# Attention rounds and dispatch jobs in a new order, and seven early weight loads issued in later rounds

## The diff under test

The queue becomes a fixed agenda: a job's round and place are written down, five places a round, so that the steps of one batch's dispatch stand in different rounds. On VectorE the sums and reciprocals of pair r - 1 (`sum_both`, before `normalise`) move to the head of round r, and the transposes `turn_local(r - 1)` from the end of the round to the middle. On GpSimd the multiplication by these reciprocals goes ahead of the pooling of q and k of pair r + 1. The zeroing of `hidT` moves from GpSimd to ScalarE. The seven early units are issued in rounds 4, 7, 10, 12, 13, 14 and 15. The matmuls between the leftover jobs become four of 512 columns in bf16.

```diff
--- before.py
+++ after.py
@@ -37,14 +37,15 @@
 NG = E * NCH
 assert FT * D == UNIT and sum(n for _, n in CHUNKS) == TT
 
-NQK, NVW, NVR, NQP, NVP, NSM, NPL, NPT, WARM = 2, 2, 2, 2, 3, 3, 2, 2, 2
+NQK, NVW, NVR, NQP, NVP, NSM, NPL, NPT, WARM = 2, 2, 2, 2, 3, 3, 2, 2, 4
 V_LAG, MIX_LAG = 2, 3
 FILL_FIRST, FILL_EARLY = 10, 6
 ROUNDS = PAIRS + MIX_LAG
 LOCAL, POOLED, MIXED, SHARED = 0, (1, 2), (3, 4), (5, 6, 7)
 UP_AT = 2 * SQ
-PLACES = 4
+PLACES = 5
 SOFT, RING = 2 * E, 7
+LOAD_AT = (4, 7, 10, 12, 13, 14, 15)
 UNIT_SLOT = [2, 3, 4, 5, 6, 0, 1, 7, 8, 9] + [2, 3, 4, 5, 6, 7] + [u % 2 for u in range(SOFT)]
 FIRST_TURN = E - TILES // 4
 ITERATIONS = 8
@@ -75,31 +76,35 @@
 def attention_plan():
 
 
-    queue, places, takers = [], {}, []
-
-    def take(place):
-        if queue:
-            job = queue.pop(0)
-            places[place] = job
-            takers.append(job)
-            if job[0] == "total":
-                queue.extend((kind, job[1]) for kind in ("max", "spread", "slots", "weights"))
-
+    agenda = {}
+    for b0 in range(B):
+        i = PPB * b0 + PPB - 1
+        r0 = i + MIX_LAG
+        for r, n, job in ((r0, 1, ("part", b0, 0)), (r0, 2, ("part", b0, 1)), (r0, 3, ("total", b0)),
+                          (r0 + 1, 2, ("max", b0)), (r0 + 2, 0, ("spread", b0)), (r0 + 2, 3, ("slots", b0)),
+                          (r0 + 3, 2, ("weights", b0))):
+            agenda[r, n] = job
+        for late, first, second in ((1, (r0 + 1, 0), (r0 + 1, 1)), (2, (r0 + 3, 0), (r0 + 3, 1)),
+                                    (3, (r0 + 3, 3), (r0 + 3, 4)), (4, (r0 + 4, 0), (r0 + 4, 4))):
+            j = i if late == 1 else i + late - 1
+            if j < PAIRS:
+                agenda[first], agenda[second] = ("x", j, 0), ("x", j, 1)
+    for i in range(PPB - 1):
+        for half in range(2):
+            agenda[i + MIX_LAG, half] = ("x", i, half)
+    places, takers = {}, []
     for r in range(ROUNDS):
         if 0 <= r - V_LAG < PAIRS:
             takers.extend([("pooled", r - V_LAG, hd) for hd in range(2)])
-        take((r, 0))
-        i = r - MIX_LAG
-        if 0 <= i < PAIRS:
-            if i % PPB == PPB - 1:
-                queue.extend([("part", i // PPB, 0), ("part", i // PPB, 1), ("total", i // PPB)])
-            queue.extend([("x", i, 0), ("x", i, 1)])
-        for n in range(1, PLACES):
-            take((r, n))
-    rest = []
-    while queue:
-        take(("rest", len(rest)))
-        rest.append(("rest", len(rest)))
+        for n in range(PLACES):
+            if (r, n) in agenda:
+                places[r, n] = agenda[r, n]
+                takers.append(agenda[r, n])
+    b0, i = B - 1, PAIRS - 1
+    late = [("x", i, 0), ("max", b0), ("x", i, 1), ("spread", b0), ("slots", b0), ("weights", b0)]
+    rest = [("rest", n) for n in range(len(late))]
+    places.update(zip(rest, late))
+    takers.extend(late)
     return places, rest, {job: n for n, job in enumerate(takers)}, takers
 
 
@@ -486,16 +491,13 @@
 
         pool_qk(0)
         for r in range(PAIRS + 1):
+            if r:
+                normalise_local(r - 1)
             if r + 1 < PAIRS:
                 pool_qk(r + 1)
-            if r:
-                normalise_local(r - 1)
             if r < PAIRS:
                 pool_v(r)
 
-        on.wait_ge(d_pe, (B - 1, "slots"))
-        on.wait_ge(d_dve, (B - 1, "total"))
-        e.memset(hidT[:, :, :, :], 0.0).then_inc(hid_zero.sem, 1)
         on.wait_ge(c_dve, "rec")
         for g in range(TILES // 4):
             if g >= 3:
@@ -622,18 +624,21 @@
             job((r, 1))
             if r < PAIRS:
                 exps_pooled(r)
-            if r % 2 and loads < RING:
+            if r in LOAD_AT:
                 e.dma_start(slots[UNIT_SLOT[loads]], wts_d[loads, :, :]).then_inc(unit_in[UNIT_SLOT[loads]].sem, 16)
                 loads += 1
             job((r, 2))
             if 0 < r <= PAIRS:
                 normalise_pooled(r - 1)
             job((r, 3))
+            job((r, 4))
         for place in rest:
             job(place)
 
         on.wait_ge(d_pe, (B - 1, "slots"))
         on.wait_ge(d_dve, (B - 1, "total"))
+        e.activation(hidT[:, :, :, :].rearrange("p e f s -> p (e f s)"),
+                     ones[:, 0:1].broadcast_to([P, E * FT * SLOTS]), ACT.Copy, scale=0.0).then_inc(hid_zero.sem, 1)
 
         def up_copy(e_):
             on.wait_ge(up_done, (e_, 0))
@@ -740,7 +745,7 @@
             e.tensor_scalar(pooled_stat[:, n, 0, :], pooled_stat[:, n, 0, :], -SCALE / POOL ** 2, None,
                             ALU.mult).then_inc(dmax.sem, 1)
 
-        def normalise(i):
+        def sum_both(i):
             n = i % NSM
             on.wait_ge(lexp, i)
             e.tensor_reduce(local_stat[:, n, 1, :], pl[:, i % NPL, :, :], AX.X, ALU.add).then_inc(soft.sem, 1)
@@ -839,6 +844,8 @@
         on.wait_ge(mask_in, "mask")
         e.tensor_copy(mask_b[:, :], mask[:, :]).then_inc(mask_made.sem, 1)
         for r in range(ROUNDS):
+            if 0 <= r - 1 < PAIRS:
+                sum_both(r - 1)
             if 0 <= r - MIX_LAG:
                 combine(r - MIX_LAG)
             if r < PAIRS:
@@ -848,11 +855,10 @@
                 max_pooled(r)
             job((r, 1))
             if 0 <= r - 1 < PAIRS:
-                normalise(r - 1)
+                turn_local(r - 1)
             job((r, 2))
             job((r, 3))
-            if 0 <= r - 1 < PAIRS:
-                turn_local(r - 1)
+            job((r, 4))
         for place in rest:
             job(place)
 
@@ -1057,9 +1063,8 @@
                 got.then_inc(turned.sem, 1)
 
         def keep_warm():
-            on.wait_ge(ones_set, "ones")
             for _ in range(WARM):
-                e.matmul(bank[LOCAL][:, 0:P], ones[:, :], ones[:, :], start=True, stop=True)
+                fill(bank[LOCAL], BANK)
 
         def values(i):
             on.wait_ge(vwin_in[i % NVW], i)
```

## The program it belongs to

```python
B, H, S, D = 4, 8, 576, 64                      # pooled attention plus a local band
out_d = sm_attn(mean4(q), mean4(k), mean4(v))   # softmax attention on 144 pooled positions
out_local = softmax(where(|i-j| < 4, q @ k.T / 8, -1e9)) @ v
x = (repeat(out_d, 4) + out_local)              # as 2304 rows of 512
# soft mixture, 8 experts of 4 slots
logits = x @ phi                                # 2304 x 32
d = softmax(logits, axis=0)                     # dispatch, over all rows
c = softmax(logits, axis=1)                     # combine
slot_out[e] = relu((d.T @ x)[e] @ w1[e]) @ w2[e]
x = c @ slot_out
# dense mixture, 8 experts on all 2304 rows
P = exp(x @ w_gate - max); 8 times: rows, then columns normalised
out = sum over e of P[:, e] * (relu(x @ w1[e]) @ w2[e])
```

## The kernel as it stood

| | before |
|---|---|
| time, median of 3 | 1147.75 us |
| profiled execution | 1150.4 us, span 1148.6 us |
| PE / DVE / ACT / POOL busy | 1086.2 / 495.7 / 353.2 / 219.6 us |
| last chain, share of the span | PE 83%, DVE 2%, ACT 1% |
| scores of pairs 0 to 15 start | 7.2 to 142.8 us |
| last rounds and jobs end, experts begin | 183.8 us |

### Profiler output for the unedited kernel

How to read it: one execution, slowest core, us unless ns; L and a number is a source line. 1 busy time by engine, 2 the same in 40 slices (tenths; PEclk the granted TensorE clock), 3 DMA queues, 4 the chain that set the end, 5 groups by cost and what they waited for, 6 DMA issues and landing times.

```text
span 1148.6 us, 14955 instructions
## 1 busy us (share of the span) xinstructions
PE 1086.2 (95%) x6235; PEld 854.7 (74%) x6235; DVE 495.7 (43%) x866; ACT 353.2 (31%) x740; POOL 219.6 (19%) x175
## 2 busy tenths in 40 slices
PE   6777878979999999999999999999999999999998
PEld 4556553457888888888888888888888888888887
DVE  4667653366334433433353335333533353335331
ACT  4536541242223222322232323232422132214210
POOL 4666511150112011201120112020202021102000
PEclk7789787979999999999999999999999999999999
DMA  8889836922010101100220022001100120000111
GB/s 240 228 253 259 248 121 274 423 76 74 1 74 3 71 1 74 41 33 1 74 74 1 1 74 74 1 1 74 74 1 10 64 74 1 1 1 28 46 39 53
DMA packets 16498, 93.49 MB, mean 81 GB/s; under 512 B 2352, under 2 KB 2736, under 8 KB 12336
## 3 DMA queue, kind: packets, MB, share of 16 engines
q1 hardware_dynamic: 15424, 77.86, 20.0%
q10 hardware_dynamic: 1008, 14.68, 3.6%
HBM read 87.82 MB, written 4.72 MB: 81 GB/s over the span
## 4 chain that ended last, share of the span: by engine, by line
PE 83%; DVE 2%; ACT 1%; issue 0%; DVEq 0%
PE banks L1290 23%; PE banks L1292 23%; PE banks L1291 23%; PE banks L1266 6%; PE banks L1195 1%; PE banks L1256 1%; PE banks L1257 1%; PE banks L1173 1%; PE banks L1185 1%; PE banks L1229 0%; PE banks L1062 0%; PE banks L1126 0%; DVE h_lo L982 0%; DVE hid_sum L889 0%; PE banks L1161 0%
## 5 line engine op out<-in xcount | busy, mean ns | idle before, releaser
L1290 PE MATMUL banks<-w_hi,h_hi 128*128 128x512 f32 x1152 | 455.3, 395 | 1.4 <-DVE acc L972 1.4
L1292 PE MATMUL banks<-w_hi,h_lo 128*128 128x512 f32 x1152 | 452.0, 392 | 0.0
L1291 PE MATMUL banks<-w_lo,h_hi 128*128 128x512 f32 x1152 | 449.4, 390 | 0.0
L956 DVE SCALAR_TENSOR_TENSOR h_lo<-banks,h_hi 128x512 fp32r<-128x512 f32 (+1 forms) x320 | 203.8, 638 | 486.8 <-ACT h_hi L691 486.8
L691 ACT ACTIVATE h_hi<-banks 128x512 fp32r<-128x512 f32 (+1 forms) x320 | 177.7, 555 | 590.4 <-PE banks L1266 590.4
L1292 PEld LDWEIGHTS banks<-w_hi,h_lo 128*128 128x128 f32 x1152 | 216.3, 188 | 51.8
L1290 PEld LDWEIGHTS banks<-w_hi,h_hi 128*128 128x128 f32 x1152 | 216.7, 188 | 48.2 <-DVE acc L972 1.9
L1291 PEld LDWEIGHTS banks<-w_lo,h_hi 128*128 128x128 f32 x1152 | 216.7, 188 | 47.7
L514 POOL TENSOR_TENSOR w_lo<-ring,w_hi 128x2048 fp32r<-128x2048 f32 x15 | 69.1, 4609 | 446.5 <-ACT w_hi L666 446.5
L1266 PE MATMUL banks<-cT,tst 128*128 128x512 f32 (+1 forms) x320 | 120.1, 377 | 1.3 <-DVE h_lo L956 1.2
L521 POOL TENSOR_TENSOR w_lo<-ring,w_hi 128x512 fp32r<-128x512 f32 x36 | 54.6, 1541 | 258.4 <-ACT w_hi L682 258.0
(11 more groups left out here) (144 smaller groups left out, 657.7 us busy)
## 6 DMA issues: line engine op xcount, KB each, us to landing
ring<-in_wts SPq DMA_DIRECT2D x25, 2048.0 KB, 7.7
ring<-in_wts ACTq DMA_DIRECT2D x7, 2048.0 KB, 12.5
vwin<-in_vwin SPq DMA_DIRECT2D x16, 384.0 KB, 7.5
qk<-in_q SPq DMA_DIRECT2D x16, 288.0 KB, 5.6
qk<-in_k SPq DMA_DIRECT2D x32, 144.0 KB, 6.3
vraw<-in_vpool SPq DMA_DIRECT2D x16, 288.0 KB
out<-acc SPq DMA_DIRECT2D x18, 256.0 KB, 2.0
mask<-in_mask SPq DMA_DIRECT2D x1, 96.0 KB, 3.0
```

Of the source, the lines that this page charges most:

```text
L956: e.scalar_tensor_tensor(out=h_lo[:, g % 2, f, 0:w], in0=z_bank(g, f)[:, 0:w], scalar=0.0, in1=h_hi[:, g % 2, f, 0:w], op0=ALU.max, op1=AL ...
L1290: e.matmul(b[:, :], h_hi[:, g % 2, f, tile], w2_hi[:, f, :], start=(f == 0), stop=False)
L1291: e.matmul(b[:, :], h_hi[:, g % 2, f, tile], w2_lo[:, f, :], start=False, stop=False)
L1292: got = e.matmul(b[:, :], h_lo[:, g % 2, f, tile], w2_hi[:, f, :], start=False, stop=(f == FT - 1))
```

## Measured

Change in run time: -1.0%.

The changed kernel takes 1135.05 us (median of 4 runs, 1133.22 to 1138.41), where the kernel before takes 1147.02 us beside it: a ratio of 0.9897, interval 0.986 to 0.9933. The prediction was 1136 us. The profiled execution took 1133.22 us, span 1131.4 us. It is the fastest of its four, and the profiled one of before (1150.4 us) is slower than all four of its own, so the two traces differ by 17.2 us of span where the medians differ by 12.

What follows compares the result with a forecast made beforehand. VectorE was taken to bound the attention rounds, TensorE only the later dense stage. A third of 37.6 us of waits, 12 us, came off 1147.75 us, other terms zero: about 1136 us, range 1123 to 1148, chance of faster 0.83.

Steps and rivals of the forecast that it cites:

- VectorE sets the pace of the rounds: Attention rounds: VectorE was taken as the pacing engine, busy 16.11 and 15.99 of 20 us, the rest mostly waiting.
- VectorE's wait for GpSimd's probabilities is taken away: Attention rounds: VectorE's transposes wait 27.4 us for GpSimd's normalised probabilities; the new order opens this wait to removal.
- Of 37.6 us of VectorE's waits a third, 12 us, is kept by the reorder: Attention rounds: 27.4 + 10.2 = 37.6 us of VectorE's waits lie on the path; an estimated third, 12 us, is gained.
- The logits' total, 10.2 us, is open too: Attention rounds: VectorE's 10.2 us wait for the logits' total was counted among the waits open to be removed.
- a discount for the keys that still have to arrive: Attention rounds: not all 37.6 us is won, as key loads must arrive over DMA engines at 0.89 to 1.03 share.
- The first unit out of round 1 helps the early keys: Round 1 of attention: taking the first weight unit out helps the early key loads; no size of its own.
- The rival, four units colliding in the last rounds, 1153 us: Rounds 12 to 15: four 2.1 MB units delay the last keys, giving about 1153 us; chance of slower 0.10.
- The wider matmuls count zero, give or take 2 us: Leftover jobs on TensorE: wider matmuls between them may cost or win back time; counted zero, give or take 2 us.
- A better clock is their gain: Leftover jobs: wider matmuls may win their cost back by a better clock in the 3.15 us of slot sums.
- The zeroing on ScalarE falls off the path: Zeroing of `hidT`, moved to ScalarE: claimed to leave the path; no size given.

## Afterwards

### Why the prediction was right, and where its account was not

The main cause: the rounds of attention lost time at two places, and the change takes time out of both. Seven early weight loads of 2 MB ("units") were issued beside the loads of keys, and the order of the softmax steps on VectorE and GpSimd put the wait for those keys between VectorE's sums and its transposes. With these two parts changed and nothing else, the kernel took 0.9906 of the time before (0.9874 to 0.9938), against 0.9897 (0.986 to 0.9933) for the whole change. With the units alone moved it took 0.9973 (0.9951 to 0.9995); with the whole change but the units in their old rounds, 0.9969 (0.9949 to 0.9989); with the whole change but the old softmax order, 0.9953 (0.9925 to 0.9981), which touches the interval of the whole.

In the traces the gains add up by round 12: it opens at 117.15 us before, at 109.12 us with the units alone moved, at 109.56 us with all but the units' move, and between 101.55 and 102.92 us in the four traces that have both parts. In the whole time both give 0.94%, more than 0.27% and 0.31% added, but this excess of 0.36% is not shown to be more than noise: from the three intervals its uncertainty is, by estimate, 0.44%. The order was never run alone either; the run with the units in their old rounds keeps the new agenda of jobs, the wide matmuls and the new zeroing.

- *VectorE sets the pace of the rounds.* Not borne out. In the rows from which this was read TensorE is as busy (17.44 and 15.16 of 20 us, VectorE 16.11 and 15.99), and once the order is changed the chain that ended last goes through the delivery of the keys: 45.4% of its first 142 us.
- *VectorE's wait for GpSimd's probabilities is taken away.* Right. It was 27.4 us, and is not in the changed kernel's list; with the old order put back into the changed kernel 14.3 us of it return.
- *Of 37.6 us of VectorE's waits a third, 12 us, is kept by the reorder.* The total was right (the medians differ by 12 us), by luck: the third was a guess, and the attribution failed. All 12 us were booked to the reorder, with a discount for the keys that still have to arrive, and the units were a remark without a term. Measured, the units' move carries about as much: without it some 4 us (0.31%) are left of the 12 us, and alone it gives some 3 us (0.27%). What the discount should have been read from is the key load itself: with the units in their old rounds GpSimd's wait for the keys grew from 35.6 to 50.6 us, and TensorE's scores waited 16.2 us for them, so a part of what VectorE no longer waited was waited for the keys.
- *The logits' total, 10.2 us, is open too.* Wrong: it is 10.7 us in the changed kernel. The agenda did not remove that wait, and with the old queue of jobs in place the two main parts gave 0.9906, the whole change's time within the intervals.
- *The first unit out of round 1 helps the early keys.* Right, but a small part of it. Six units went out ahead of round 12 before, three do now, and a key load with a unit issued beside it or up to 5.3 us ahead of it took 10.5 to 14.1 us (in one case 8.7 us) on the chains of the changed kernel and of the run with the units in their old rounds; ahead of the first unit one took 5.5 us.
- *The rival, four units colliding in the last rounds, 1153 us.* The collision came, but the rise to 1153 us did not (a figure that was no sum of the 22 us of transfer named with it). From round 12 to the last piece of the transposed x, GpSimd waited 9.1 and 5.5 us for keys in two traces of the changed kernel, and 2.4 us before; the windows of v, issued among the late units, took 15.24 and 18.02 us on the chain, where such loads took 2.9 to 6.7 us before. That stretch took 52.2 and 47.7 us in the two traces and 48.3 us before; with the units alone moved it took 52.6 us, 4.3 us more than before. Two traces of one kernel differ by as much in it, so what the late units cost is not settled.
- *The wider matmuls count zero, give or take 2 us.* The traces fit that: 1.3 us more on the chain at the full clock. With the old matmuls put back the kernel measured 0.985 (0.982 to 0.988), some 5 us below the whole change, with intervals that overlap; of the 5.1 us between the two traces 3.9 us lie where both kernels run the same instructions. Whether the matmuls cost more than 1.3 us stays open. *A better clock is their gain* is not shown: with the old ones the granted clock was 1.00 (2.4 GHz) behind the last rounds as well, and in a second trace with the wide ones it fell to 0.61 there for 4 us, and from the last rounds to the experts took 15.1 us instead of 13.4 us. In the kernel before it was 0.50 (1.2 GHz) from 172 to 176 us, and the slot sums took 3.15 us instead of 1.84 us; it was 0.50 for 4 us there too in both runs that kept the old matmuls and the old queue of jobs. What decides it is open.
- *The zeroing on ScalarE falls off the path.* Right, and worth a term: on GpSimd it held an operation of VectorE on the chain for 1.3 us, which the last section shows.

### What to carry to other kernels

Ahead of pricing a wait that a reorder removes, follow it to what released the engine that was waited for; if that is a load, read the price from the same load with and without traffic beside it. A large prefetch that is needed late is kept away from small loads that are needed soon, and the stretches behind the stage show where there is room: here the units still went out among the last loads of v, while the DMA engines stood idle from 144 to 152 us (nobody ran the kernel with the units there). Two changes to one stage are run singly and together, and compared stage by stage: the units alone won 8.0 us by round 12 in the trace and lost 4.3 us in the rounds behind it, which the whole time, 0.27% lower, does not show.

### What the runs showed of the hardware

A small operation on VectorE took six times as long while GpSimd zeroed a tile. In the kernel before, `hidT` is zeroed on GpSimd at the moment at which VectorE makes the scaled selector on the chain:

```profile
179.60 1.80 POOL L498 MEMSET hidT<- 128x2048 f32 x1 [21.86 <-DVE slot_stat L825]
179.70 0.16 DVE L862 RECIPROCAL drec<-drec 128x1 f32<-128x1 f32 x1
179.90 1.54 DVE L864 TENSOR_SCALAR sel_n<-sel,drec 128x32 f32<-128x32 f32 x1
```

In the changed kernel the zeroing is ScalarE's, and the same operation runs beside it:

```profile
165.97 1.91 ACT L640 ACTIVATE hidT<-ones 128x2048 f32<-128x2048 f32 x1 [3.62 <-DVE slot_stat L830]
...
166.30 0.24 DVE L870 TENSOR_SCALAR sel_n<-sel,drec 128x32 f32<-128x32 f32 x1
```

The selector (`sel_n`) ended at 181.44 us, as the zeroing did (181.40 us), and took 1.54 us instead of 0.24 us: 1.3 us of the chain, which shows as busy time of VectorE and in no row of waits. It was 1.54 us again in the two experiments that left the zeroing on GpSimd. The Trainium skill, "SBUF — State Buffer", Who interferes with whom, states that VectorE and GpSimd share a port pair, that a VectorE operation in a mode of two ports is blocked until a GpSimd instruction that came first ends, and that `tensor_scalar` can be one; the trace agrees with that in these three lines, and the reciprocal between them, 0.16 us, was not held. No row shows in which mode the selector ran.
